# Linear attention and two MLP layers: the k-v product per head, and another order in the first step of layer one

### Which function is being tuned?

```python
q_s = exp(q - max(q, axis=-1)); q_s /= sum(q_s, axis=-1) + 1e-9
k_s = exp(k - max(k, axis=2));  k_s /= sum(k_s, axis=2) + 1e-9
kv  = einsum('bhsd,bhse->bhde', k_s, v)
x   = einsum('bhsd,bhde->bhse', q_s, kv)      # -> 2304 x 512
h   = x @ w_in1;  x = (s * relu(h)**2 + b) @ w_out1      # 512 -> 2048 -> 512
h   = x @ w_in2;  out = (h * tanh(softplus(h))) @ w_out2
```

### What was edited?

For each pair of heads, the k-v product was a matmul of 128 stationary columns by 130 moving columns, of which only the two diagonal blocks are used. It becomes two matmuls of 64 by 65, one for each head, written to the two halves of the bank's partitions. The sums of both heads then lie in one column, so one addition of EPS replaces two. In step 0 of tile 0, VectorE does `square` and `g_lo` before `q_max`, `q_shift` and `k_max`. ScalarE copies the second part of `w_in`'s high weights inside step 0, after `g_hi` and `q_exp`, instead of before the relu of step 0.

```diff
--- before.py
+++ after.py
@@ -163,7 +163,7 @@
 
         SPLIT_ORDER = [(w, layer, i) for layer in range(2) for i in range(NG) for w in ('in', 'out')]
 
-        FIRST_HI = {2: ('out', 1), 4: ('in', 2), 6: ('out', 2), 8: ('in', 3), 10: ('out', 3)}
+        FIRST_HI = {0: ('in', 1), 2: ('out', 1), 4: ('in', 2), 6: ('out', 2), 8: ('in', 3), 10: ('out', 3)}
         FIRST_LO = {1: ('in', 1), 3: ('out', 1), 5: ('in', 2), 7: ('out', 2), 9: ('in', 3), 11: ('out', 3)}
         NEXT_HI = {6: ('in', 0), 9: ('out', 0), 10: ('in', 1), 13: ('out', 1), 14: ('in', 2)}
         NEXT_LO = {7: ('in', 0), 10: ('out', 0), 11: ('in', 1), 14: ('out', 1), 15: ('in', 2)}
@@ -404,7 +404,6 @@
                     split_hi(0, 0, x_units=0, parts=[p - 2])
             split_hi(0, 0, x_units=0, parts=range(NP - 2, NP))
             wout_hi_part(0, 0)
-            win_hi_part(0, 1)
             act.wait_ge(sb_in, 32)
 
             def tile_a(T, attention):
@@ -545,16 +544,14 @@
             def kv_norm(n):
                 dve.wait_ge(kv_done, n.u + 1)
                 bank = n.bank[0]
-                for h in range(PAIR):
-                    rows = slice(h * D, (h + 1) * D)
-                    last = nc.vector.tensor_scalar_add(ksum[rows, n.p, :], bank[rows, (h + 1) * VW - 1:(h + 1) * VW], EPS)
+                last = nc.vector.tensor_scalar_add(ksum[:, n.p, :], bank[:, VW - 1:VW], EPS)
                 last.then_inc(ksum_done, 1)
                 dve.wait_ge(ksum_done, n.u + 1)
                 nc.vector.reciprocal(kinv[:, n.p, :], ksum[:, n.p, :]).then_inc(kinv_done, 1)
                 dve.wait_ge(kinv_done, n.u + 1)
                 for h in range(PAIR):
                     rows = slice(h * D, (h + 1) * D)
-                    last = nc.vector.tensor_scalar(kv[rows, n.p, h * D:(h + 1) * D], bank[rows, h * VW:h * VW + D],
+                    last = nc.vector.tensor_scalar(kv[rows, n.p, h * D:(h + 1) * D], bank[rows, 0:D],
                                                    kinv[rows, n.p, :], None, ALU.mult)
                 last.then_inc(kvn_done, 1)
 
@@ -627,7 +624,8 @@
                 for f in range(FC):
                     p, i = f // STEPS, f % STEPS
                     n = Unit(T + 1, p) if attention else None
-                    if attention and i == 0:
+                    first = isinstance(T, int) and T == 0 and f == 0
+                    if attention and i == 0 and not first:
                         q_max(n)
                         q_shift(n)
                         k_max(n)
@@ -639,6 +637,10 @@
                         kv_norm(n)
                     square(T, f, w)
                     g_lo(T, f, w)
+                    if first:
+                        q_max(n)
+                        q_shift(n)
+                        k_max(n)
                     if isinstance(T, int) and T == 0 and f in FIRST_LO:
                         kind, part = FIRST_LO[f]
                         lo_part(kind, 0, part)
@@ -760,8 +762,10 @@
                     pe.wait_ge(qT_taken[1], n.u + 1)
                 pe.wait_ge(n.v_in, n.nv_in)
                 for j in range(J):
-                    last = nc.tensor.matmul(n.bank[0][:, 0:PAIR * VW], n.kj[:, j, :], n.v[:, :, j, :],
-                                            start=(j == 0), stop=(j == J - 1))
+                    for h in range(PAIR):
+                        rows = slice(h * D, (h + 1) * D)
+                        last = nc.tensor.matmul(n.bank[0][rows, 0:VW], n.kj[:, j, rows], n.v[:, h, j, :],
+                                                start=(j == 0), stop=(j == J - 1))
                 last.then_inc(kv_done, 1)
 
             def q_transpose(n, halves=(0, 1)):
```

### What does the profiler show before the change?

The page is one execution under the profiler, slowest core; times in us unless marked ns, Lnnn a source line. Parts: engine busy times, 40 slices in busy tenths (PEclk is TensorE's granted clock), DMA queues, the critical chain, the costliest instruction groups (busy, mean ns, idle before and its releaser), DMA issues.

```text
span 888.6 us, 11126 instructions
## 1 busy us (share of the span) xinstructions
PE 865.1 (97%) x4132; PEld 717.5 (81%) x4132; DVE 613.5 (69%) x1037; ACT 378.7 (43%) x621; POOL 26.6 (3%) x30
## 2 busy tenths in 40 slices
PE   9789999999999999999999899998999999999998
PEld 4578888888888888888997678897888788878886
DVE  8787776665475554222466889688797779778975
ACT  4445433332333323222356555455454445445443
POOL 2300000000000000000000000000000000000000
PEclk9799999999999999999999999999999999999999
DMA  9921111111111100000153000100000000000001
GB/s 227 339 53 40 25 29 28 41 41 41 41 40 40 40 0 1 1 1 0 49 190 143 1 0 1 48 1 1 25 1 0 12 36 0 0 28 19 0 0 48
DMA packets 60645, 36.15 MB, mean 41 GB/s; under 512 B 48320, under 2 KB 50368, under 8 KB 60608
## 3 DMA queue, kind: packets, MB, share of 16 engines
q1 hardware_dynamic: 60608, 35.66, 14.2%
HBM read 30.93 MB, written 4.72 MB: 40 GB/s over the span
## 4 chain that ended last, share of the span: by engine, by line
PE 80%; DVE 11%; ACT 6%; issue 2%; POOL 1%; DMA 0%; DVEq 0%; ACTq 0%
PE H L796 38%; PE Y L810 21%; PE Y L824 17%; PE H L763 2%; PE H L784 2%; ACT t L458 1%; DVE g L702 1%; DVE t L674 1%; ACT t L460 1%; DVE wout_lo L598 1%; DVE t L679 1%; ACT wout_hi L360 1%; DVE t L684 1%; PE H L775 1%; DVE win_lo L598 1%
## 5 line engine op out<-in xcount | busy, mean ns | idle before, releaser
L796 PE MATMUL H<-xs_hi,win_hi 128*128 128x512 f32 (+1 forms) x640 | 240.8, 376 | 7.7 <-DVE g_raw L697 3.3
L796 PE MATMUL H<-xs_hi,win_lo 128*128 128x512 f32 (+1 forms) x640 | 236.8, 370 | 0.0
L796 PE MATMUL H<-xs_lo,win_hi 128*128 128x512 f32 (+1 forms) x640 | 236.7, 370 | 0.0
L824 PE MATMUL Y<-wout_hi,g 128*128 128x512 f32 x576 | 190.1, 393 | 5.4 <-DVE g L702 5.4
L810 PE MATMUL Y<-g,wout_hi 128*128 128x512 f32 (+1 forms) x640 | 183.3, 371 | 0.7 <-DVE g L582 0.7
L796 PEld LDWEIGHTS H<-xs_hi,win_hi 128*128 128x128 f32 x640 | 121.4, 190 | 30.0 <-DVE g_raw L697 4.0
L796 PEld LDWEIGHTS H<-xs_hi,win_lo 128*128 128x128 f32 x640 | 121.3, 190 | 20.8
L796 PEld LDWEIGHTS H<-xs_lo,win_hi 128*128 128x128 f32 x640 | 121.4, 190 | 20.4
L824 PEld LDWEIGHTS Y<-wout_hi,g 128*128 128x128 f32 x576 | 108.7, 189 | 30.9 <-DVE g L702 8.7
L810 PEld LDWEIGHTS Y<-g,wout_hi 128*128 128x128 f32 x640 | 115.2, 189 | 20.1 <-DVE g L582 0.9
L577 DVE SCALAR_TENSOR_TENSOR g_raw<-g_raw,s_col 128x512 f32<-128x512 f32 (+1 forms) x80 | 55.5, 694 | 96.4 <-ACT g_raw L381 96.1
(11 more groups left out here) (73 smaller groups left out, 823.2 us busy)
## 6 DMA issues: line engine op xcount, KB each, us to landing
win_raw<-in_moe_w_in_dram SPq DMA_DIRECT2D x8, 1024.0 KB, 7.0
wout_raw<-in_moe_w_out_dram SPq DMA_DIRECT2D x8, 1024.0 KB, 7.3
g_flat<-in_v_dram SPq DMA_DIRECT2D x32, 144.0 KB, 3.3
out_dram<-xy SPq DMA_DIRECT2D x18, 256.0 KB, 2.1
qbuf<-in_q_dram SPq DMA_DIRECT2D x24, 144.0 KB, 2.8
kbuf<-in_k_dram SPq DMA_DIRECT2D x24, 144.0 KB, 2.9
raw<-in_k_dram SPq DMA_DIRECT2D x4, 288.0 KB, 3.9
raw<-in_q_dram SPq DMA_DIRECT2D x4, 288.0 KB, 6.1
```

What stands on the lines that cost most here:

```text
L796: last = nc.tensor.matmul(Hb[f % banks][:, 0:w], a[:, i, cols], m[:, i, 0:w], start=(i == 0 and n == 0), stop=(i == KC - 1 and n == XPASS ...
L824: last = nc.tensor.matmul(Y[i][:, :], g[:, f % LAG_B, a, rows], m[:, f, :], start=(f == 0 and n == 0), stop=(f == FC - 1 and n == XPASS - 1))
```

### What were the times without the change?

| what | value |
|---|---|
| median time | 891.26 us (889.41 to 893.04, 3 runs) |
| profiled execution | 890.38 us, span 888.6 us |
| TensorE matmul busy | 865.1 us (97%) |
| VectorE busy | 613.5 us (69%) |
| ScalarE busy | 378.7 us (43%) |
| GpSimd busy | 26.6 us (3%) |
| chain that ended last | PE 80%, DVE 11%, ACT 6% |

### What was predicted before the run?

TensorE, busy 97% of the span, was taken to bound the kernel: 891.3 us, plus 1.4 for step 3's later start, minus 4.0 for the product, given as 888.6 us, range 883.5 to 895.5.

### Did it help?

About level: a run takes 0.29% less time than it did.

The kernel after takes 889.49 us (median of 20 runs, 887.44 to 890.12), the kernel before 891.93 us (median of 20, 889.13 to 893.96). The ratio is 0.9971, 95% interval 0.9962 to 0.998: about 0.3% faster. The profiled execution took 889.46 us, its span is 887.7 us.

A forecast was written before the change was run, and what follows sets the result against it.

The forecast's parts named there:

- the sum: Whole kernel: 891.3 us before, plus 1.4 for step 3's later start, minus 4.0 for the product, given as 888.6 us.
- The product: k-v product on TensorE, 12 units in the back-to-back stretch: per-head matmuls save 4.0 us in all.
- a middle between 0 and 8.0: k-v product: 0 saved if instructions run one by one, 8.0 us if column halves run side by side; 4.0 taken.
- The same stream if they run one by one: k-v product: 24 instructions of 65 columns cost TensorE as much as 12 of 130, so 0 saved.
- The bound of 0 saved: k-v product, low end: without overlap of the column halves, the per-head instructions save nothing.
- The start of step 3: Tile 0, layer one: the up-projection waits for step 1's relu, now behind the 1.90 us weight copy; about 1.4 us later.
- The way to the other side: k-v product: halved instructions cost 70 ns instead of 56, 12 units lose 4.1 us, ending at 896.8; slower given 0.22.

### Why was the prediction right, and where its steps were off?

The forecast was 888.6 us, 2.7 us below the 891.3 us measured then, with a range of 883.5 to 895.5 us; measured were 889.49 us against 891.93 us, 2.4 us (0.3%) less. (Its terms, 891.3 + 1.4 - 4.0, add up to 888.7.) The main cause of the gain is the product per head: with that part of the change alone the kernel took 889.38 us against 891.39 us (ratio 0.9963), the same as the whole change, and with the new order alone 890.86 us (ratio 0.9991, whose interval reaches 1.0). That the amount came out so near is in part luck: the product saved less than the sum said, the order cost more by the traces, and layer two, which the sum did not look at, seems to have given some of it back.

**The product, forecast to save 4.0 us over twelve units, a middle between 0 and 8.0.** The mechanism was right: a unit's product fell from 1.34 to 0.85 us of TensorE because the two heads' matmuls lie in the two column halves of the array and overlap when they come by turns. With the heads one after the other the same 24 instructions took 1.36 us, and the one run of that kernel 893.72 us. The Trainium skill, "TensorE: Matmul & The Clock Gate" (Part 3: Packing small matmuls), says that matmuls in distinct column groups run concurrently; the runs agree that two halves overlap, though with 1.6 times the rate (1.36 / 0.85) and not 2. Whether it is the matmuls or their weight loads that overlap, the traces don't tell. A term was missing: the twelve matmuls right behind a product take 2.94 us instead of 2.73, so 0.49 us became about 0.27 us a unit. With the product alone, the last of the twelve products starts 2.95 us earlier in the trace, where 4.0 us were forecast for all twelve.

**"The same stream if they run one by one".** That 24 instructions of 65 moving columns cost as much as 12 of 130 took the price of an instruction to go with its moving columns. With weights of full width and 65 moving columns instead of 130 one instruction still took 110 ns (112 before), and the kernel 913.1 us. It is the 64 stationary columns that brought a lone instruction to 57 ns. The bound of 0 saved was right for another reason than the one given.

**The start of step 3, forecast 1.4 us later.** This was worked out to within 0.1 us: the wait grew from 2.88 to 4.22 us and the start moved by 1.3 us, since the weight copy went from a spot with slack to one between the exponential and the second relu. With the copy put back and the rest kept, the wait was 2.5 us and the kernel took 888.02 us (ratio 0.9951 to the kernel before, where the whole change has 0.9971; the two intervals just overlap). The missing term is the clock behind the wait: step 3's up-projection takes 4.38 us before and 5.49 us after, because TensorE stays at 1.2 GHz longer (51.7 to 55.1 us before, 52.7 to 59.5 us after). Its size varies between executions: the new order alone had 5.49 us in one trace and 4.62 us in another, and put the last product 2.6 and 1.25 us later.

**What the sum did not look at: layer two.** By the traces, product and order together put the end of the attention work only 0.6 us ahead, and the median is 2.4 us shorter. The kernel before is slowed in layer two because the clock falls behind TensorE's waits at 488 and 613 to 620 us (granted clock 0.91 from 480 to 500 us and 0.96 from 600 to 640 us). Matmuls with no use, put into those waits, took the kernel before from 892.51 to 890.37 us. The traces of the kernel after and of the new order alone show full clock there, that of the kernel before doesn't. That the rest of the 2.4 us comes from there is argued from these traces and not shown: the kernel after took 1.3 us less with the same matmuls added (888.22 us), and the filled pair still lies 2.15 us apart. Half of the 20 executions of the kernel before took 892.55 us or more, and none of those was traced. Why the clock falls in one execution behind a wait and not in another behind the same wait stays open.

**The way to the other side, 896.8 us if weight loads or issue made each halved instruction cost 70 ns,** did not come: by turns an instruction takes 35 ns, and even grouped by half 57. Its 896.8 us also lay outside the forecast's own range.

### What carries over to other kernels?

Two small matmuls whose outputs lie in the two halves of the partitions are worth issuing by turns (0.85 us a unit instead of 1.34); grouped by half they brought nothing (1.36 us), and the first full-width matmuls behind them gave part of the gain back. On an engine that works in order, ask of a moved instruction which one now stands behind it: here a weight copy of 1.9 us left the first relu's path and entered the second's, which TensorE waits for. And a wait of TensorE costs more than its length if the clock falls behind it, and whether it falls varied here from one execution to the next, so one trace needs a look at the other executions' times and clocks beside it. Filling such waits with matmuls that nothing reads was faster than leaving them empty (890.37 us instead of 892.51).

### What did the runs show of the hardware that was not expected?

- The trace shows each f32 matmul of the k-v product as two instructions. One with 128 stationary columns took 110 ns with 65 moving columns and 112 ns with 130. With 64 stationary and 65 moving columns it took 57 ns next to others of its half and 35 ns by turns between the halves.
- The twelve 128x512 matmuls behind a half-width product took 0.21 us longer (2.94 us instead of 2.73), by turns or not; behind 24 full-width instructions of 65 moving columns they took 2.82 us.
- The kernel after, with the weight copy put back ahead of the first relu and with added matmuls in the waits of tile 0 and layer two, ran in 885.65 to 886.43 us, a spread of 0.8 us, where the kernel before spreads over 4.5 us. The granted clock over its whole span was 0.992 in each of its runs.
